# Two chained feed-forward layers behind a channel attention: where the first two tiles' x are split, and in what pieces

**Profile.** How to read it: one execution, slowest core, us unless ns; L and a number is a source line. 1 busy time by engine, 2 the same in 40 slices (tenths; PEclk the granted TensorE clock), 3 DMA queues, 4 the chain that set the end, 5 groups by cost and what they waited for, 6 DMA issues and landing times.

```text
span 1174.1 us, 14428 instructions
## 1 busy us (share of the span) xinstructions
PE 1155.3 (98%) x5166; PEld 965.2 (82%) x5166; DVE 649.8 (55%) x759; ACT 531.4 (45%) x816; POOL 235.7 (20%) x151
## 2 busy tenths in 40 slices
PE   8989999999999999999999999999999999999998
PEld 7778877878888888888988888888888888888888
DVE  6875889889677577577754333333333333333333
ACT  5754654655555655655644333333333333333332
POOL 0000466446234134134221100000000000000000
PEclk9999999999999999999999999999999999999999
DMA  9610020120110110110110200101001010000000
GB/s 355 245 58 1 1 77 18 59 76 5 33 36 1 37 36 0 36 32 1 36 37 1 68 9 29 37 1 36 6 29 36 0 36 5 31 31 0 18 19 14
DMA packets 20239, 46.49 MB, mean 40 GB/s; under 512 B 1760, under 2 KB 3040, under 8 KB 19936
## 3 DMA queue, kind: packets, MB, share of 16 engines
q1 hardware_dynamic: 20192, 45.88, 11.1%
HBM read 33.56 MB, written 12.32 MB: 39 GB/s over the span
## 4 chain that ended last, share of the span: by engine, by line
PE 93%; DVE 4%; DMA 1%; ACT 1%; issue 1%; SPq 0%; DVEq 0%; ACTq 0%
PE bank L677 18%; PE bank L678 18%; PE bank L679 18%; PE y_psum L677 13%; PE y_psum L678 12%; PE y_psum L679 12%; PE bank L684 2%; DMA qk_raw<-k 1%; DVE hidden L614 1%; DVE hidden_lo L617 1%; DVE wo_lo L607 1%; DVE w_lo L603 0%; ACT act_out L423 0%; PE y_psum L798 0%; PE y_psum L799 0%
## 5 line engine op out<-in xcount | busy, mean ns | idle before, releaser
L617 DVE TENSOR_TENSOR hidden_lo<-hidden,hidden_hi 128x512 fp32r<-128x512 f32 (+1 forms) x336 | 266.9, 794 | 119.0 <-ACT hidden_hi L437 110.9
L677 PE MATMUL y_psum<-hidden_hi,wo_hi 128*128 128x512 f32 (+1 forms) x672 | 259.6, 386 | 8.6 <-DVE hidden_lo L617 8.6
L679 PE MATMUL y_psum<-hidden_hi,wo_lo 128*128 128x512 f32 (+1 forms) x672 | 258.8, 385 | 0.0
L678 PE MATMUL y_psum<-hidden_lo,wo_hi 128*128 128x512 f32 (+1 forms) x672 | 258.7, 385 | 0.0
L614 DVE TENSOR_TENSOR hidden<-act_out 128x512 f32<-128x512 f32 (+1 forms) x192 | 185.4, 966 | 119.5 <-ACT act_out L423 118.8
L614 DVE TENSOR_TENSOR hidden<-bank,act_out 128x512 f32<-128x512 f32 (+1 forms) x144 | 97.9, 680 | 264.0 <-PE bank L679 259.9
L423 ACT ACTIVATE act_out<-bank 128x512 f32<-128x512 f32 (+1 forms) x192 | 113.2, 590 | 228.2 <-PE bank L679 212.0
L437 ACT ACTIVATE hidden_hi<-hidden 128x512 fp32r<-128x512 f32 (+1 forms) x144 | 89.7, 623 | 224.9 <-DVE hidden L614 224.9
L305 POOL TENSOR_TENSOR x_lo<-x_raw,x_hi 128x1024 fp32r<-128x1024 f32 (+1 forms) x24 | 58.0, 2416 | 548.5 <-ACT x_hi L396 496.8
L677 PEld LDWEIGHTS y_psum<-hidden_hi,wo_hi 128*128 128x128 f32 x672 | 126.1, 188 | 35.8 <-DVE hidden_lo L617 8.4
L434 ACT ACTIVATE act_out<-bank 128x512 f32<-128x512 f32 (+1 forms) x144 | 84.9, 589 | 147.9 <-PE bank L679 147.9
(11 more groups left out here) (98 smaller groups left out, 1202.1 us busy)
## 6 DMA issues: line engine op xcount, KB each, us to landing
qk_raw<-q SPq DMA_DIRECT2D x11, 512.0 KB, 8.2
qk_raw<-k SPq DMA_DIRECT2D x11, 512.0 KB, 10.2
x_raw<-vT SPq DMA_DIRECT2D x11, 512.0 KB, 4.6
normalised_x<-y SPq DMA_DIRECT2D x11, 512.0 KB, 3.0
x_raw<-normalised_x SPq DMA_DIRECT2D x11, 512.0 KB, 4.1
outT<-y SPq DMA_DIRECT2D x11, 512.0 KB, 3.0
win_raw<-w_in SPq DMA_DIRECT2D x4, 512.0 KB, 10.6
qk_raw<-w_out SPq DMA_DIRECT2D x2, 1024.0 KB, 12.2
```

What stands on the lines that cost most here:

```text
L617: dve.tensor_tensor(hidden_lo[:, f % SLOTS, 0:w], hidden[:, f % 2, 0:w], f32(hidden_hi[:, f % SLOTS, 0:w]), ALU.subtract).then_inc(hidden_ ...
L677: pe.matmul(out, left[0], right[0], start=start, stop=False)
L678: pe.matmul(out, left[0], right[1], start=False, stop=False)
L679: return pe.matmul(out, left[1], right[0], start=False, stop=stop)
```

**Old kernel.**

| what | before |
|---|---|
| median of the runs | 1175.85 us |
| profiled execution, its own time and its span | 1175.87 us, 1174.1 us |
| PE busy, share of the span | 1155.3 us, 98% |
| DVE / ACT / POOL busy | 649.8 / 531.4 / 235.7 us |
| first matmul of layer 1 | 63.15 us |
| first "down" matmul of layer 1 | 70.45 us |
| longest of PE's waits behind the loads of q and k | 3.0 us, on hidden_lo |
| matmuls from 80 to 90 us, at a granted clock of 1.00 | 46 |

**Computes.**

```python
# attention over channels: q, k, v are (6016, 256); a is 256x256
s = kn.T @ qn / tau            # kn, qn: k and q divided by the norm of each column
a = softmax(s)
x = v @ a                      # (6016, 256)
# layer 1, 256 -> 2048 -> 256
h = np.maximum(x @ w_in, 0.0)
x = h * h @ w_out
# layer 2, 256 -> 1536 -> 256
xn = x / rms * rms_g
g = xn @ w_gate
x = (g * sigmoid(g)) * (xn @ w_val) @ w_out2
```

**Modification.** The load of x of tile 1 is issued right behind that of tile 0, ahead of the two loads of w_out. ScalarE makes the high part of tile 1's x in the head, behind tile 0's, ahead of the softmax's exponential, and no longer in tile 0. GpSimd makes each low part of x in two instructions of 512 columns instead of one of 1024 (all 24 tiles), tile 0's as soon as its high part is there; tile 1's stays behind the second half of the softmax. VectorE makes w_out's low cut n two parts of w1 later; the last two cuts follow steps 0 and 1 of tile 0.

```diff
             load_x(vT_t, 0, 0, 0)
+            load_x(vT_t, 1, 1, 1)
             sp.wait_ge(group_scored, 9)
             sp.wait_ge(qk_squared, 9)
             for half in range(2):
...
-            load_x(vT_t, 1, 1, 1)
...
             def x_low(t, n, buf):
                 w = width(t)
                 pool.wait_ge(x_hi_done, n + 1)
-                pool.tensor_tensor(x_lo[:, buf, :, 0:w], x_raw[:, buf, :, 0:w], f32(x_hi[:, buf, :, 0:w]),
-                                   ALU.subtract).then_inc(x_lo_done, 1)
+                for c in range(DC):
+                    pool.tensor_tensor(x_lo[:, buf, c, 0:w], x_raw[:, buf, c, 0:w], f32(x_hi[:, buf, c, 0:w]),
+                                       ALU.subtract).then_inc(x_lo_done, 1)
...
+            x_low(0, 0, 0)
             pool.wait_ge(attnT_lo_done, DC)
-            x_low(0, 0, 0)
             x_low(1, 1, 1)
...
             x_high(0, 0, 0, 0)
+            x_high(0, 1, 1, 1)
             for c in range(DC):
                 act.wait_ge(max_ready, c + 1)
                 act.activation(expd[:, c, :], score[:, c, :], ACT.Exp, bias=minus_max[:, c:c + 1], scale=k_rnorm[:, c:c + 1],
...
-                    if f == (0 if first else 7):
+                    if f == 7 and not first:
...
+            def wo1_low(n):
+                at = slice(n * TILE, (n + 1) * TILE)
+                dve.wait_ge(wo1_hi_done, n + 1)
+                dve.tensor_tensor(flat(wo1_lo)[:, at], wo1_raw[:, at], f32(flat(wo1_hi)[:, at]), ALU.subtract).then_inc(wo1_lo_done, 1)
+
             for n in range(W1_PARTS):
...
-                at = slice(n * TILE, (n + 1) * TILE)
-                dve.wait_ge(wo1_hi_done, n + 1)
-                dve.tensor_tensor(flat(wo1_lo)[:, at], wo1_raw[:, at], f32(flat(wo1_hi)[:, at]), ALU.subtract).then_inc(wo1_lo_done, 1)
+                if n >= 2:
+                    wo1_low(n - 2)
...
                     finish(F1 * t + f, f, w, (r, r))
+                    if known(t, 1) and f < 2:
+                        wo1_low(WO1_CUTS - 2 + f)
```

More of the change, by code:

```diff
@@ L216, in load_x @@
                 if not known(n, 2):
-                    sp.wait_ge(x_lo_done, n - 1)
+                    sp.wait_ge(x_lo_done, DC * (n - 1))
                 sp.dma_start(x_raw[:, buf, :, 0:width(t)], columns(source, t)).then_inc(x_loaded[buf], 16)
@@ L756, in up1 @@
                 if f == 0:
-                    pe.wait_ge(x_lo_done, t + 1)
+                    pe.wait_ge(x_lo_done, DC * (t + 1))
                 if known(t, 1) and f < BANKS:
@@ L768, in up2 @@
                 if f == 0:
-                    pe.wait_ge(x_lo_done, TILES + t + 1)
+                    pe.wait_ge(x_lo_done, DC * (TILES + t + 1))
                 if known(t, 1) and f < 2:
```

**Forecast.** The prediction took TensorE, busy 98% of the span, as the bound, so only its waits about the end of the head could pay: 3.8 + 1.6 - 0.2 = 5.2 us, giving 1170.6 us, range 1169.0 to 1173.0.

**Effect.** The edit hardly moved the run time (-0.47%).

The kernel with the change takes 1170.29 us (median of 5 runs, 1170.01 to 1172.43), the one before 1175.86 us (5 runs, 1175.33 to 1176.74). The ratio is 0.9953, 95% interval 0.9941 to 0.9965: 5.6 us less.

A forecast was written before the change was run, and what follows sets the result against it.

The forecast's parts named there:

- the clock: Behind the gap before the first "down": without it, 9.55 us of matmuls at full clock hold 42 instead of 35, worth 1.6 us.
- the gap and the wait in w1 together: End of the head: w1's part 5 doesn't wait and the first "down" starts near 66.6 instead of 70.45, 3.8 us.
- VectorE's parts of w1: In the head: w1's low parts, which read an accumulator and took 0.75 us beside GpSimd, lie under GpSimd's remaining work.
- the fuller head: Before the exponential: ScalarE's second high part and GpSimd's early low part beside the reciprocal and maximum, 0.2 us allowed against the gain.
- The other side: GpSimd holds the reciprocal chain 2.4 us, tile 1's late load holds the exponential 2 us, clock still falls: 1176.3 us.
- splitting by halves moves no wait: All tiles: GpSimd's low part of x in two instructions moves no wait of TensorE later on; no gain counted.

**Why the prediction was right.**

**The main cause.** The change gains 5.6 us (1175.86 to 1170.29) because GpSimd's subtractions for x no longer run beside VectorE subtractions that TensorE soon waits for. Before, one of them stretched the low part of step 0's hidden values from 0.69 to 2.72 us, and TensorE stood idle for 3.2 us before its first "down" product; another stretched the first low cut of w_out to 2.22 us, which held part 5 of w1 (the softmax multiplied into w_in) and made TensorE wait 0.59 us. After the change all of these are gone, and the first "down" comes 3.89 us earlier, counted from the first turn of the softmax. The rest is the clock.

**The gap.** The prediction gave 3.8 us for the gap and the wait in w1 together; 3.89 us were measured. That the collision makes the gap was shown by putting GpSimd's two subtractions for tile 1's x alone back beside step 0: the low part of the hidden values took 1.67 us instead of 0.69, TensorE waited 0.98 us, and 1.33 us of the gain were lost. VectorE's parts of w1, which take one input from an accumulator, stayed at 0.75 us beside GpSimd, as the prediction took from the row of before. The Trainium skill, page "SBUF — State Buffer", section "Who interferes with whom", says that a VectorE instruction with two inputs in SBUF contends with a GpSimd instruction that reads SBUF, that such contention is an exclusive lock, and that a VectorE instruction with at most one SBUF input, outside the modes that use both ports, does not contend. The traces agree: 2.22 us against 0.68 for a cut of w_out, 0.75 us both ways for a part of w1, and 1.75 us for a reciprocal with GpSimd beside it or not.

**The clock.** The prediction added 1.6 us for matmuls that would no longer run slowly behind the gap. With twelve extra matmuls put into the gap of the kernel before, and the first "down" left where it was, the granted clock behind it was 1.00 instead of 0.66 (five microseconds each), and 1.58 us were gained from the first turn of the softmax to the end. So this term is right in cause and size: the engine had been idle for 3.2 us, and 0.8 us after it began again the matmuls went at half clock, the 1.2 GHz level, 0.43 us from one to the next instead of 0.23. The term was worked out with 42 matmuls in 9.55 us, the pace of 0.23 us. By the count of 46 in ten microseconds that it named beside it the term would be 44 matmuls and about 1.9 us; that count also takes in matmuls begun before the stretch, and the pace gave the better figure. The Trainium skill, page "TensorE: Matmul & The Clock Gate", section "What's actually happening", says that the clock follows how busy the array has recently been and that 1.2 GHz is the idle level; the traces here agree, with gaps of up to 1.14 us in tile 0 that cost no clock.

**The sum.** 3.89 and 1.58 make 5.47 of the 5.62 us that the two traces differ by from the turn to the end; TensorE's later waits fell from 5.6 to 5.5 us. The predicted 1170.6 us stood beside 1170.29. The prediction took off 0.2 us for the fuller head, where ScalarE makes a second high part and GpSimd lies beside the reciprocal. That was a little too much. In the profile after the change the norms came late; from VectorE's first step on them to the exponential it took 3.37 us, against 3.29 before. With GpSimd undivided, where the norms were in time, the turn came 4.04 us behind that step, against 4.03 before.

**The other side.** The prediction named as a danger that GpSimd's early low part holds up the reciprocal by 2.4 us, that tile 1's load lands late, and that the clock falls all the same. None of it happened: with GpSimd undivided and begun 0.06 us behind it, the reciprocal took its usual 1.75 us, ScalarE went from the high part of tile 0's x to that of tile 1's without a pause, and the clock was 1.00 behind the turn. GpSimd's early halves did stretch something in the profile after the change, a low part of w_in (1.59 us instead of 1.22), but nothing waited for it.

**What the prediction did not say** is how little each part adds to the other. Moving x alone, with GpSimd's instructions undivided, gains 3.63 us; moving w_out's cuts alone gains 4.07 us; the two together 5.52. Either one leaves no wait above 1.14 us in the first tile, where one of 3.04 us stood, and so each alone wins back the 1.6 us of the clock, which can be won only once. GpSimd's subtraction in two halves gains 0.79 us while w_out's cuts stay in place and 0.1 us in the changed order, which is no more than spans given to 0.1 us can tell. So "splitting by halves moves no wait" held for the whole change, and of the parts tried the halves are the one that could be left out. Making GpSimd's low part of tile 0's x earlier was never tried without the move of tile 1's, so what it gives by itself is not shown.

**What to carry to other kernels.**

When an instruction of VectorE lasts several times its usual length, look for the GpSimd instruction that ends just before it, and then choose among what paid here: move GpSimd's work under VectorE instructions with an accumulator operand, put the urgent VectorE instruction ahead of it, or cut GpSimd's instruction in two (0.79 us where the collision stayed, nothing clear where it was gone). Price a gap in front of TensorE with the slow matmuls behind it: here 3.2 us of idle time cost 4.8. And don't add up the gains of two parts that each remove the same fall of the clock.

**What the runs showed of the hardware that was not expected.**

How long VectorE is held can be read off. Six times in these traces a 512-column subtraction of VectorE met an undivided one of GpSimd for x. VectorE's began 0.2 to 0.7 us behind GpSimd's, took 2.22 to 2.90 us, and ended 0.54 to 0.56 us behind it each time; alone it takes 0.68 us. So it did next to nothing while GpSimd ran. The halves show the same: GpSimd's first half took 1.30 us and VectorE's cut of w_out ended 0.55 us behind it.

Cutting GpSimd's subtraction in halves doesn't halve the damage: VectorE slipped in between (1.10 us instead of 2.22), but the second half, started later, caught the next such instruction too (1.13 us), and GpSimd's pair took 3.01 us instead of 2.54, or 3.92 where hidden_lo and a cut of w_out came between and behind them.

The loads at the very start vary from run to run in a way that the clock magnifies. TensorE's wait for its third group of k was 0.75 us in the profile of the kernel before and 2.33 us after, with the same code. The third group began 1.0 us later for it; then the granted clock was 0.66 for five microseconds, the next 152 matmuls took 34.76 us instead of 33.07, and the turn of the softmax came 2.1 us later. In three more profiles of kernels with this same start, waits of 1.92 and 2.42 us there were followed by a lower clock, and one of 1.74 us was not.
